# Second-half projections reordered, and the next batch's key statistics moved into the MoE steps

**Profile.** One profiled execution on the slowest core, in us unless ns is written; L12 is line 12 of the kernel. 1 busy time (PEld: TensorE's weight loads), 2 busy tenths in 40 slices (PEclk: granted clock), 3 DMA queues, 4 the chain that ended last, 5 costly groups with the idle time before them and its releaser, 6 DMA issues.

```text
span 499.2 us, 8337 instructions
## 1 busy us (share of the span) xinstructions
PE 455.3 (91%) x3247; PEld 386.1 (77%) x3247; DVE 249.4 (50%) x512; ACT 193.0 (39%) x578; POOL 28.8 (6%) x36
## 2 busy tenths in 40 slices
PE   6887994799998789947998999999999999999997
PEld 3556993588776569935876889989998899889985
DVE  6886274688649972746996365321212122122201
ACT  6865435456426874354773244210211021002100
POOL 2056800000000000000000000000000000000000
PEclk9778998699999999986999999999999999999999
DMA  8874640000094053000000741003100220011001
GB/s 269 225 194 122 195 154 0 1 2 0 14 294 150 15 201 127 1 0 1 1 2 1 273 163 72 0 32 117 43 0 22 86 82 0 21 44 63 0 22 42
DMA packets 19267, 38.08 MB, mean 76 GB/s; under 512 B 2112, under 2 KB 7328, under 8 KB 19232
## 3 DMA queue, kind: packets, MB, share of 16 engines
q1 hardware_dynamic: 17504, 34.45, 21.9%
q10 hardware_dynamic: 1728, 3.15, 1.7%
HBM read 30.42 MB, written 6.29 MB: 74 GB/s over the span
## 4 chain that ended last, share of the span: by engine, by line
PE 72%; DVE 16%; ACT 5%; issue 4%; DMA 2%; SPq 1%; ACTq 0%; DVEq 0%
PE ps_s L502 35%; PE ps_t L502 23%; PE ps_o L502 5%; PE ps_x L502 4%; PE ps_t L662 3%; DVE nmaxM L1177 2%; DVE KL L1125 2%; DVE nmaxA L1086 2%; ACT KH L912 1%; ACT PM L929 1%; DVE vsum L1237 1%; DVE PTM L1188 1%; DVE PTA L1104 1%; DMA VT<-in_vT 1%; DVE XT_l L1111 1%
## 5 line engine op out<-in xcount | busy, mean ns | idle before, releaser
L502 PE MATMUL ps_s<-UT_h,ch_h 128*128 128x384 f32 x192 | 65.0, 338 | 0.0
L502 PE MATMUL ps_s<-UT_h,ch_l 128*128 128x384 f32 x192 | 64.9, 338 | 0.0
L502 PE MATMUL ps_s<-UT_l,ch_h 128*128 128x384 f32 x192 | 64.9, 338 | 0.0
L1065 ACT ACTIVATE HID_h<-ps_s 128x384 fp32r<-128x384 f32 x48 | 23.6, 492 | 94.5 <-PE ps_s L502 94.5
L1386 DVE SCALAR_TENSOR_TENSOR HID_l<-ps_s,HID_h 128x384 fp32r<-128x384 f32 x48 | 26.8, 557 | 66.5 <-ACT HID_h L1065 66.5
L502 PE MATMUL ps_t<-ch_h,HID_h 128*128 128x512 f32 x144 | 56.7, 394 | 0.0
L502 PE MATMUL ps_t<-ch_h,HID_l 128*128 128x512 f32 x144 | 56.2, 390 | 0.0
L502 PE MATMUL ps_t<-ch_l,HID_h 128*128 128x512 f32 x144 | 56.1, 389 | 0.0
L1394 DVE TENSOR_TENSOR OS<-ps_t,UR 128x512 f32<-128x512 f32 x12 | 8.3, 692 | 83.6 <-PE ps_t L502 83.6
L929 ACT ACTIVATE PM<-ps_s,nmaxM 128x128 f32<-128x128 f32 (+5 forms) x48 | 30.1, 634 | 25.1 <-DVE nmaxM L1177 24.8
L862 ACT ACTIVATE PA<-ps_s,nmaxA 128x120 f32<-128x120 f32 x96 | 33.4, 372 | 9.3 <-DVE nmaxA L1086 9.3
(11 more groups left out here) (197 smaller groups left out, 896.6 us busy)
## 6 DMA issues: line engine op xcount, KB each, us to landing
VW<-in_vw SPq DMA_DIRECT2D x12, 384.0 KB, 8.2
KP<-in_kT SPq DMA_DIRECT2D x8, 384.0 KB, 6.9
VT<-in_vT SPq DMA_DIRECT2D x8, 384.0 KB, 6.0
u_rows<-US ACTq DMA_DIRECT2D x12, 256.0 KB, 2.6
ch_raw<-in_ch SPq DMA_DIRECT2D x4, 768.0 KB, 6.6
US<-u_rows SPq DMA_DIRECT2D x4, 768.0 KB, 6.3
ch_raw<-in_ch SPq DMA_DIRECT2D x12, 256.0 KB, 4.7
UR<-u_rows SPq DMA_DIRECT2D x4, 768.0 KB, 4.6
```

What stands on the lines that cost most here:

```text
L502: return pe.matmul(out, lhsT, rhs, start=start, stop=stop)
L1065: act.activation(HID_h[:, m, :], bank[m % 4][:, 0:GS], ACT.Relu).then_inc(g_hh, 1)
```

**Timings so far.**

- time, median of 3 runs: 499.69 us (499.27 to 501.33)
- the profiled execution's own time: 501.26 us
- its span: 499.2 us
- TensorE matmul busy: 455.3 us (91%)
- VectorE busy: 249.4 us (50%)
- ScalarE busy: 193.0 us (39%)
- chain that ended last: PE 72%, DVE 16%, ACT 5%, issue 4%, DMA 2%

**Task.**

```python
# 1. attention: 8 heads of 64; a window of +-15 keys and 24 block keys (the maximum of 32 keys each)
k_sum = k.reshape(B, H, nb, block, D).max(axis=3)
v_sum = v.reshape(B, H, nb, block, D).mean(axis=3)
scores_all = concat([where(mask_l, scale * q @ k.T, -1e9), scale * q @ k_sum.T + log(block)])
a = softmax(scores_all)
x = a @ concat([v, v_sum])                    # becomes (B, 768, 512)
# 2. mixture of four attention experts, the best two per token weighted by a softmax of x @ w_gate
for e in range(E):
    q, k, v = x @ wq[e], x @ wk[e], x @ wv[e] # 768 x 64 each
    a = softmax(causal(scale * q @ k.T))
    out += gate[e] * (a @ v @ wo[e])
# 3. token mixing (768 -> 256 -> 768), then channel mixing (512 -> 1536 -> 512), both with a residual
```

**Change tried.** The second half's projections now go keys first (groups 4 and 5), then queries (6 and 7). On VectorE the ten links of the gate calculation all stand ahead of the low part of group 4; the maxima of units 0 and 1 stand after the low parts of groups 4 and 5 instead of 5 and 6; the weights of token block 0 move ahead of the step loop; and the low part of group 7 moves behind the first copy of transposes. On ScalarE the gate's exponential stands ahead of group 4. The next batch's key maxima (`ksum`, one per pair of heads) are taken in MoE steps 4, 6, 8 and 10, those of pairs 0 and 1 with the fill of KW; before, those of pairs 0 and 1 stood after the MoE steps and those of pairs 2 and 3 in the next attention. ScalarE's key windows of the next batch move from behind the MoE steps into steps 5, 7 and 9. TensorE's order of instructions keeps its form.

```diff
--- before.py
+++ after.py
@@ -73,6 +73,11 @@
 
 PACED = ((3, 4, 5), (6, 7, 8), (9, 10, 11))
 Q_FIRST = 3 * P
+
+PROJECTIONS = [(0, 0, 0), (0, 0, 1), (0, 1, 0), (0, 1, 1), (1, 1, 0), (1, 1, 1), (1, 0, 0), (1, 0, 1)]
+
+NEXT_KEYS_AT = (4, 6, 8, 10)
+NEXT_CUT_AT = (5, 7, 9)
 
 DIRECT = (4, 2)
 
@@ -594,7 +599,7 @@
 
             def m_project(b, g):
 
-                n, key, pair = g // 4, (g // 2) % 2, g % 2
+                n, key, pair = PROJECTIONS[g]
                 if g in (0, 2):
                     pe.wait_ge(c_lo, N_WK if key else N_WQ)
                 if 1 <= g < 4:
@@ -1006,10 +1011,10 @@
                         m_project_hi(b, 2)
                 m_project_hi(b, 3)
                 m_value(b, 3)
+                act.wait_ge(m_g, b * NGATE + 3)
+                act.activation(gate_e[:, :, :], gate_x[:, :, :], ACT.Exp).then_inc(m_ge, 1)
                 m_project_hi(b, 4)
                 m_project_hi(b, 5)
-                act.wait_ge(m_g, b * NGATE + 3)
-                act.activation(gate_e[:, :, :], gate_x[:, :, :], ACT.Exp).then_inc(m_ge, 1)
                 m_exps(b, 0)
                 m_project_hi(b, 6)
                 m_exps(b, 1)
@@ -1027,9 +1032,8 @@
                         m_x2(b, TURN_AT.index(k - 1))
                     if not more and k in SPLIT_AT:
                         ch1_hi(SPLIT_AT[k])
-                if more:
-                    for i in range(3):
-                        key_windows(b + 1, 0, i)
+                    if more and k in NEXT_CUT_AT:
+                        key_windows(b + 1, 0, NEXT_CUT_AT.index(k))
                 m_out_hi(b, TQ - 1)
                 m_x2(b, TQ - 1)
                 for m in range(KT):
@@ -1216,20 +1220,20 @@
                 dve.tensor_tensor(X2_l[:, t, :], ps_x[:, :], X2_h[:, t, :].bitcast(F32),
                                   ALU.subtract).then_inc(m_xl, 1)
 
-            def key_maxima(b, pairs):
-
-                for r in pairs:
-                    dve.wait_ge(ld_k[r], b * 16 + 16)
-                    dve.tensor_reduce(ksum[:, r, :].rearrange("p (w i) -> p w i", i=2),
-                                      KP[:, r, WINDOW:WINDOW + S].rearrange("p (w i j) -> p w i j", w=NW, i=2),
-                                      AX.X, ALU.max).then_inc(a_ksum, 1)
-                if b > 0 and pairs[0] == PAIRS // 2:
+            def key_maxima(b, r):
+
+                dve.wait_ge(ld_k[r], b * 16 + 16)
+                dve.tensor_reduce(ksum[:, r, :].rearrange("p (w i) -> p w i", i=2),
+                                  KP[:, r, WINDOW:WINDOW + S].rearrange("p (w i j) -> p w i j", w=NW, i=2),
+                                  AX.X, ALU.max).then_inc(a_ksum, 1)
+
+            def fill_maxima(b, r):
+                dve.wait_ge(a_ksum, b * PAIRS + (r + 1))
+                if b > 0 and r == PAIRS // 2:
                     for t in range(NUS):
                         dve.wait_ge(st_u[t], b * 16)
-                for r in pairs:
-                    dve.wait_ge(a_ksum, b * PAIRS + (r + 1))
-                    dve.tensor_scalar(KW[:, r, :, WK:KC], ksum[:, r, :].unsqueeze(1).broadcast_to([P, NW, NB]),
-                                      SCALE, None, ALU.mult).then_inc(a_kfill, 1)
+                dve.tensor_scalar(KW[:, r, :, WK:KC], ksum[:, r, :].unsqueeze(1).broadcast_to([P, NW, NB]),
+                                  SCALE, None, ALU.mult).then_inc(a_kfill, 1)
 
             def value_sums(b, pairs):
                 for r in pairs:
@@ -1281,7 +1285,10 @@
                     if k >= NU:
                         a_x_lo(b, k - 3)
                     if k in KEYS_AT:
-                        key_maxima(b, (2 + KEYS_AT.index(k),))
+                        pair = PAIRS // 2 + KEYS_AT.index(k)
+                        if b == 0:
+                            key_maxima(b, pair)
+                        fill_maxima(b, pair)
                     if k in SUMS_AT:
                         value_sums(b, (2 + SUMS_AT.index(k),))
                     if k == NU + 1:
@@ -1294,16 +1301,13 @@
                     dve.wait_ge(m_pv, b * TQ + (t + 1))
                     dve.tensor_copy(VE[:, t, :], value_bank[t]).then_inc(m_v2, 1)
                 gate_steps = gate(b)
+                advance(gate_steps, 10)
                 m_project_lo(b, 4)
-                advance(gate_steps, 2)
+                m_maxima(b, 0)
                 m_project_lo(b, 5)
-                advance(gate_steps, 2)
-                m_maxima(b, 0)
+                m_maxima(b, 1)
                 m_project_lo(b, 6)
-                m_maxima(b, 1)
-                advance(gate_steps, 3)
-                m_project_lo(b, 7)
-                advance(gate_steps, 3)
+                m_weights(b, 0)
                 for k in range(2, MU + 3):
                     if k - 2 in TURN_AT:
                         m_x2_lo(b, TURN_AT.index(k - 2))
@@ -1311,10 +1315,12 @@
                         m_out_lo(b, TURN_AT.index(k - 1))
                     if k < MU - 1:
                         m_maxima(b, k)
-                    if k + 1 in SPREAD_AT:
+                    if k + 1 in SPREAD_AT[1:]:
                         m_weights(b, SPREAD_AT.index(k + 1))
-                    if 2 <= k <= MU + 1:
+                    if k <= MU + 1:
                         m_to_sbuf(b, k - 2)
+                    if k == 2:
+                        m_project_lo(b, 7)
                     if k == MU - 1:
                         m_maxima(b, k)
                     if not more and k - 1 in SPLIT_AT:
@@ -1323,8 +1329,11 @@
                         m_normalise(b, SPREAD_AT.index(k))
                     if k - 2 in TURN_AT:
                         sum_x2(b, TURN_AT.index(k - 2))
-                if more:
-                    key_maxima(b + 1, (0, 1))
+                    if more and k in NEXT_KEYS_AT:
+                        pair = NEXT_KEYS_AT.index(k)
+                        key_maxima(b + 1, pair)
+                        if pair < PAIRS // 2:
+                            fill_maxima(b + 1, pair)
                 m_out_lo(b, TQ - 1)
                 m_x2_lo(b, TQ - 1)
                 for m in range(KT):
@@ -1368,7 +1377,10 @@
             fill(mask_m[second, 2, WK - WINDOW:WK], NEG / 32)
             fill(mask_m[second, 2, 0:WK - WINDOW], 0.0)
             fill(mask_m[second, 0:2, 0:WK], 0.0)
-            key_maxima(0, (0, 1))
+            for r in range(2):
+                key_maxima(0, r)
+            for r in range(2):
+                fill_maxima(0, r)
             a_maxima(0, 0)
             a_maxima(0, 1)
             value_sums(0, (0,))
```

**After the run.** Change in run time: -4.2%.

The changed kernel takes 479.06 us (median of 4 runs, 478.07 to 481.56) against 500.34 us before (median of 4, 499.27 to 501.33): ratio 0.9583, 95% interval 0.9539 to 0.9626. The profiled execution took 478.07 us with a span of 475.9 us; it was the fastest of the four, with a mean granted clock of 0.993 where the other three had 0.982 to 0.989.

The account below looks back on a forecast made before the run. Bound, where projections meet MoE steps, by a ScalarE-VectorE ping-pong, not TensorE. 499.7 less 22.6 us for two stalls gives 477, key maxima's 1.5 us gain and cost offsetting; with 1.5 us for refill, 478.5 us, range 473 to 486.

Parts of the forecast that it names:

- ping-pong of ScalarE and VectorE: Where projections meet the first MoE steps: TensorE stands 4.5 us for exponentials and 5.3 us for the first copy of transposes.
- Where the transposes of unit 1 would land: Second batch, old durations laid out in the new order: about 218 instead of 227.93 us, 9.8 us less.
- key groups drained early, earlier maxima and halved late groups: At the join: two key groups drained while TensorE projects, maxima earlier, late groups at half cost; transposes 9.8 us earlier.
- The clock: Steps behind the standstill, where the granted clock averaged 0.81, should run at full clock: 1.5 us more per batch.
- The key statistics: the mis-sized term: Key maxima leave the next attention and the MoE steps' end, worth perhaps 1.5 us; in MoE steps about 1.5 us back.
- a copy would be delayed by a few tenths each: Key maxima in MoE steps, PE busy 41.70 of 43 us, VectorE 30.23: copies may be delayed, about 1.5 us.
- The refill: An allowance of 1.5 us added to the forecast time for a pipeline that refills with less in hand.
- the prediction's 22.6 us for both joins: Saving where projections meet MoE steps: the same stall in both batches, 2 x 11.3 us.
- The way to the other side: Stall moves to gate chain and key groups ahead of unit 0's maxima, key maxima stretch steps: 503 us; slower 0.02.

**Why the prediction was right, point by point.**

The measured gain is 21.3 us (500.34 to 479.06 us; 478.5 was forecast). Its main cause: at the join between a batch's projections and its MoE steps, TensorE stood 9.8 us waiting on work of VectorE and ScalarE that stood in the wrong order. After the change it stands 1.0 us. The join, from unit 0's first score matmul to the first transposes of `raw`, is 10.18 us shorter: 8.8 us of waits and 1.4 us of work that now runs at the full clock. In the two batches that is 20.4 us. The new order of work alone made it: with the key statistics put back the joins kept their length and the kernel took 478.8 us.

- **What bounded the join.** The prediction took it for a ping-pong of ScalarE and VectorE, with TensorE waiting 4.5 and 5.3 us. Right: with one place alone changed in the old kernel, the last low part moved behind the first copy of transposes, the 5.3 us wait shrank to 0.5 us, the 4.5 us wait stayed, and the kernel took 490.6 us. With all places changed, but queries first and the key statistics as before, the 4.5 us wait was gone too, waits of 1.7 and 1.1 us were left, and it took 483.07 us.
- **Where the transposes of unit 1 would land.** The layout of old durations in the new order said 218 instead of 227.93 us. They start 206.75 us after the start of the span, and the second batch's unit 0 begins 11.58 us earlier in the changed trace, which makes 218.33 on the old time axis. Right to 0.4 us: 9.6 us earlier, where 9.8 was counted.
- **Which part of the order does it.** Here the forecast was better than its reasons. The prediction credited key groups drained early, earlier maxima and halved late groups together; the first and the last of these come of keys first. It did not name the move of the last low part behind the first copy, though its layout contained it. The joins measured 21.76 us before, 20.29 with keys first alone, 16.99 with the last low part later alone, 13.09 with all places changed but queries first, 11.58 with all. So of 10.18 us per batch the last low part's place is worth 4.77, the places of the gate, the maxima and the first weights 3.90 on top, and keys first 1.51 on top (1.47 by itself). Places are 85% of it, keys first 15%. Which of the gate, the maxima and the first weights made the 3.90 us was not tested. The medians give keys first somewhat more, and with all places changed the runs with keys first have the higher mean clocks (0.982 to 0.993 against 0.965 to 0.982): without the new key statistics the places took the kernel to 483.07 us and keys first on top to 478.8, 4.3 us more; with them queries first took 487.76 us against 479.06.
- **The clock.** 1.5 us per batch was forecast for steps behind the standstill that would run at full speed. The stage behind the join took 46.57 and 47.58 us before; at full clock it takes 44.82 us in the first batch (key statistics as before, so the same order of work) and 46.13 in the second: 1.75 and 1.45 us. With the eight transposes ahead of it, which the prediction counted among these steps and which took 1.06 us for 1.94, it is 2.3 and 2.0 us. Right in kind, and low by 0.5 to 0.8 us per batch. Before, the granted clock was 0.50 to 0.52 from 220.6 to 233.8 us, after TensorE had stood for most of the 4.6 us ahead of that. After, it stays at 1.00. The Trainium skill, page "TensorE: Matmul & The Clock Gate", Part 1, knows two rates, 1.2 and 2.4 GHz, of which idleness brings the lower; the rows agree in both, with 0.80 us for a score matmul of 512 columns at the lower and 0.50 us at the higher.
- **The key statistics: the mis-sized term.** The prediction let the next batch's key maxima cost about 1.5 us in the MoE steps and give 1.5 us back in the next attention. They cost 2.92 us and give 0.95: with them put back, the first batch's MoE stage shrank from 47.74 to 44.82 us and the stretch up to the next batch's unit 0 grew from 67.86 to 68.81 us. The step that failed was to price them by VectorE's spare share of the stage (30.23 of 43 us busy). That a copy would be delayed by a few tenths each was the wrong wait, too: each of the four 0.95 us reductions stands right ahead of the low part that the output projection waits for, and TensorE waited 2.8 us there, up to 0.95 us at a time, instead of 0.3. So this part of the change loses a net 2.0 us by the stages; the timed runs (478.8 against 479.06 us) are too coarse to confirm it.
- **The refill.** 1.5 us was allowed for a pipeline with less in hand. The two waits that remain in a join, 0.57 and 0.43 us, are inside the 10.18 us, so no such term is seen. It happened to cover most of the 2.0 us that the key statistics lost, and the rest was covered by the clock: the prediction's 22.6 us for both joins measured 23.5 (twice 9.6, with 2.3 and 2.0 of the clock). 23.5 less 2.0 is 21.5 us, where 22.6 less 1.5 was forecast. The sum came so close partly by luck, because errors of 1 to 2 us cancelled; the stated range would have held without that.
- **The way to the other side**, a stall that merely moves ahead of unit 0's maxima, did not come: TensorE waits 0.43 us for the exponentials and 0.57 us for the copy in a join, and for nothing else there. VectorE does 10.63 us of work in the 12 us of projections where it did 5.68.

The Trainium skill, page "Perfetto Trace Analysis", Optimization Strategy, advises to find the gaps of the limiting engine and ask how the dependencies behind them can start sooner. Here that was a matter of order alone: no work was removed, and VectorE's busy time went from 249.4 to 248.7 us.

What stays open: the kernel with queries first and the new key statistics took 487.8 us, some 5 us more than its join lengths give, with granted clocks of 0.965 to 0.975 in its slower executions. By an estimate from the stages whose clock fell (0.33 to 0.40 us lost per us at half clock) those clocks hold nearly all of the difference to its fastest execution. That the short waits in its joins let the clock fall is the likely reason, and one such fall was measured at 1.3 us in a kernel with the same joins. But it is not shown: the slower executions have no trace, and their clock can have been low in the start of the kernel as well.

**What to carry to other kernels.**

Where one engine feeds another in a fixed order, go through the helper engine's queue at each change of stage and ask of each item who waits for it next: an item that nobody needs soon must not stand ahead of a copy or a maximum that frees the busy engine. To price such a move, lay the old durations out in the new order; that hit the join here to 0.4 us. To price work added to a stage with spare capacity, look at what stands directly behind it in the queue, not at the busy share.

**What the runs showed of the hardware that was not expected.**

- The same waits do not always bring the same clock. With two waits of 1.72 and 1.10 us in each batch, the granted clock stayed at 1.00 behind the first batch's and fell to a mean of 0.64 for 4 us behind the second's, in one execution; it cost 1.3 us. Removing the last microsecond or two of a standstill can so be worth more than its length: there the two waits were 2.8 us and the fall behind them 1.3 us more.
- A stretch at half clock costs less than half its length: the MoE stage grew by 0.33 to 0.40 us per us of it, in six cases (1.75 us for 4.5 us at half clock, 0.90 us for 2.8).
- The start of the kernel, in which TensorE's work is the same in all variants up to the first batch's unit 0, took 69.14 to 72.84 us in the profiled executions. Part of that goes with the clock: the two executions with 6.8 us at half clock in it took 69.14 and 69.15 us, the five with 13.7 to 17.1 us took 70.79 to 72.84. A difference of 2 us between two variants has to be read from the lengths of stages, not from single spans.
